# Attention stage of a dense-attention and mixture-of-experts kernel: one padded 128-partition transfer a round for queries, keys and values, with the pooled values turned by TensorE

### Which function is being tuned?

```python
def _attn_ref(q, k, v):                       # (4, 8, 576, 64)
    B, H, S, D = q.shape
    factor, Sd, scale = 4, S // 4, 1.0 / np.sqrt(D)
    q_d = q.reshape(B, H, Sd, factor, D).mean(axis=3)
    k_d = k.reshape(B, H, Sd, factor, D).mean(axis=3)
    v_d = v.reshape(B, H, Sd, factor, D).mean(axis=3)
    out_d = sm_attn(q_d, k_d, v_d)            # softmax attention
    out_up = np.repeat(out_d, factor, axis=2)
    mask = np.abs(pos[:, None] - pos[None, :]) < factor
    scores = np.where(mask, scale * q @ k.T, -1e9)
    out_local = softmax(scores) @ v
    return out_up + out_local
# then x = _moe_ref(x, ...); return _moe2_ref(x, ...)
```

### Which lines change?

Queries, values (channels on partitions) and keys in two versions, one for each head with zeros in the other head's partitions and at the edges, come from one host-made array, `spans`, of 4 x 587 elements for each of 128 partitions. The three transfers of queries and keys and the one of raw values become one. The zeroing on VectorE goes. GpSimd pools all four parts with two additions in place of six, now with zeros among them. The pooled scores are two matmuls over 128 rows and 288 columns in place of four over 64 rows and 144 columns. The pooled values now have their channels on partitions, so TensorE transposes them (two transposes a round), in a shared bank, and ScalarE copies them out. The windowed values come as before.

```diff
-NQK, NVW, NVR, NQP, NVP, NSM, NPL, NPT, WARM = 3, 3, 3, 2, 3, 3, 2, 2, 4
+NIN, NVW, NQP, NVP, NSM, NPL, NPT, WARM = 3, 3, 2, 3, 3, 2, 2, 4
+VALUE, QUERY, KEY = 0, 1, 2
@@ attention_plan: order of the shared banks
+        if r < PAIRS:
+            takers.append(("value", r))
         if 0 <= r - V_LAG < PAIRS:
             takers.extend([("pooled", r - V_LAG, hd) for hd in range(2)])
@@ sync
-            e.dma_start(qk[n][:, 0, 0:S], q_d[i, :, :]).then_inc(qk_in[n].sem, 16)
-            for hd in range(2):
-                rr = slice(DH * hd, DH * (hd + 1))
-                e.dma_start(qk[n][rr, 1 + hd, EDGE:EDGE + S], k_d[i, rr, :]).then_inc(qk_in[n].sem, 16)
-            e.dma_start(vraw[:, i % NVR, :, :, :], vpool_d[i, :, :, :, :]).then_inc(vraw_in[i % NVR].sem, 16)
+        def load_spans(i):
+            n = i % NIN
+            if i >= NIN:
+                on.wait_ge(scored, i - NIN)
+                on.wait_ge(halved, i - NIN)
+            e.dma_start(spans[n], in_d[i, :, :, :]).then_inc(spans_in[n].sem, 16)
@@ gpsimd
+        def pool_spans(i):
+            n = i % NIN
+            on.wait_ge(spans_in[n], i)
             if i:
-                on.wait_ge(v_pooled, i - 1)
+                on.wait_ge(pooled_made, i - 1)
+            src = spans[n][:, :, EDGE:EDGE + S].rearrange("p a (g j) -> p a g j", j=POOL)
+            e.tensor_tensor(half[:, :, :, :], src[:, :, :, 0:2], src[:, :, :, 2:4], ALU.add).then_inc(halved.sem, 1)
+            on.wait_ge(halved, i)
             if i >= NQP:
                 on.wait_ge(pscored, i - NQP)
+                on.wait_ge(v_turned, i - NQP)
+            e.tensor_tensor(pooled[:, i % NQP, :, :], half[:, :, :, 0], half[:, :, :, 1],
+                            ALU.add).then_inc(pooled_made.sem, 1)
@@ scalar, at the start of round r, before turn_pooled(r - 2)
+        def copy_values(i):
+            on.wait_ge(v_turned, i)
+            if i >= NVP:
+                on.wait_ge(pv_done, i - NVP)
+            e.activation(v_pool[:, i % NVP, :, :],
+                         shared_bank(("value", i))[0:SPH, 0:2 * P].rearrange("p (a d) -> p a d", a=2),
+                         ACT.Copy).then_inc(v_copied.sem, 1)
@@ vector
-        zero_edges(qk2)
...
-        zero_edges(qk1)
@@ tensor
             for m in range(2):
-                for hd in range(2):
-                    rr = slice(DH * hd, DH * (hd + 1))
-                    got = e.matmul(bank[POOLED[hd]][0:SPH, SP * m:SP * (m + 1)],
-                                   qk_pool[rr, i % NQP, 0, SPH * m:SPH * (m + 1)], qk_pool[rr, i % NQP, 1, :],
-                                   start=True, stop=True)
+                got = e.matmul(bank[POOLED[m]][0:SPH, 0:2 * SP].rearrange("p (h k) -> p h k", h=2),
+                               pooled[:, i % NQP, QUERY, SPH * m:SPH * (m + 1)], pooled[:, i % NQP, KEY:KEY + 2, :],
+                               start=True, stop=True)
+        def turn_values(i):
+            b = take_bank(("value", i))
+            for kh in range(2):
+                got = e.transpose(b[0:SPH, P * kh:P * (kh + 1)], pooled[:, i % NQP, VALUE, SPH * kh:SPH * (kh + 1)],
+                                  ident[:, :])
+            got.then_inc(v_turned.sem, 1)
@@ tensor, in each round
                 scores(r)
+                turn_values(r)
```

More of the change, by code:

```diff
@@ L134, in dense_plan, with program @@
     return plan
-def program(nc, q_d, k_d, vwin_d, vpool_d, wts_d, phi_d, gate_d, ident_d, sel_d, mask_d, out_d):
+def program(nc, in_d, vwin_d, wts_d, phi_d, gate_d, ident_d, sel_d, mask_d, out_d):
     F32, F32R, BF16 = mybir.dt.float32, mybir.dt.float32r, mybir.dt.bfloat16
@@ L157, in program @@
     first = ExitStack()
-    qk2 = sb(first, "qk2", [P, 2, 3, KAT])
+    in_a = sb(first, "in_a", [P, 1, 4, KAT])
+    v_pool = sb(first, "v_pool", [SPH, NVP, 2, P])
     first.close()
@@ L165, in program @@
     prob = sb(whole, "prob", [P, TT + 1, E + 1])
-    assert N + KT * P + P + D + (TT + 1) * (E + 1) >= 2 * 3 * KAT
+    assert N + KT * P + P + D + (TT + 1) * (E + 1) >= 4 * KAT + NVP * 2 * P
     ring2 = sb(whole, "ring2", [P, 2, UNIT])
@@ L187, in program @@
     ident_b = sb(attn, "ident_b", [P, P], BF16)
-    qk1 = sb(attn, "qk1", [P, 1, 3, KAT])
+    in_b = sb(attn, "in_b", [P, 2, 4, KAT])
     vwin = sb(attn, "vwin", [P, NVW, NB, P])
[L190 to L194, removed]
+    half = sb(attn, "half", [P, 4, SP, 2])
+    pooled = sb(attn, "pooled", [P, NQP, 4, SP])
     pl = sb(attn, "pl", [P, NPL, 2 * NB, BK])
@@ L200, in program @@
     attn.close()
-    qk = [qk2[:, 0, :, :], qk2[:, 1, :, :], qk1[:, 0, :, :]]
+    spans = [in_a[:, 0, :, :], in_b[:, 0, :, :], in_b[:, 1, :, :]]
     local_stat, pooled_stat = stat[:, :, :, 0:2 * NB], stat[0:SPH, :, :, 2 * NB:]
@@ L251, in program @@
     mask_in = mark("mask", ["mask"], 16)
-    qk_in = [mark(f"qk{n}", [(i, a) for i in range(n, PAIRS, NQK) for a in range(3)], 16) for n in range(NQK)]
+    spans_in = [mark(f"spans{n}", range(n, PAIRS, NIN), 16) for n in range(NIN)]
     vwin_in = [mark(f"vwin{n}", range(n, PAIRS, NVW), 16) for n in range(NVW)]
-    vraw_in = [mark(f"vraw{n}", range(n, PAIRS, NVR), 16) for n in range(NVR)]
     unit_in = [mark(f"weights{n}", [u for u in range(2 * SOFT) if UNIT_SLOT[u] == n], 16) for n in range(len(slots))]
@@ L259, in program @@
     pscored = mark("pscored", range(PAIRS))
+    v_turned = mark("values_turned", range(PAIRS))
     turned = mark("turned", [(i, hd) for i in range(PAIRS) for hd in range(2)])
@@ L267, in program @@
     ones_set = mark("ones", ["busy", "ones"])
-    qk_zero = mark("qk_zero", [(tile, n) for tile in range(2) for n in range(7)])
     mask_made = mark("mask_made", ["ident", "mask"])
@@ L283, in program @@
     up_made = mark("up", range(PAIRS))
+    v_copied = mark("pooled_values", range(PAIRS))
     x_copied = mark("x_copied", cuts)
@@ L288, in program @@
     stat_set = mark("stat_set", ["set"])
-    qk_halved = mark("qk_halved", [(i, a) for i in range(PAIRS) for a in range(3)])
-    qk_pooled = mark("qk_pooled", range(PAIRS))
+    halved = mark("halved", range(PAIRS))
+    pooled_made = mark("pooled", range(PAIRS))
     dprob = mark("pooled_prob", range(PAIRS))
     lprob = mark("local_prob", range(PAIRS))
-    v_halved = mark("v_halved", range(PAIRS))
-    v_pooled = mark("v_pooled", range(PAIRS))
     hid_zero = mark("hidden_zero", ["zero"])
@@ L357, in bank_given_back @@
         kind, *of = job
-        return {"pooled": lambda: (pdT_copied, tuple(of)),
+        return {"pooled": lambda: (pdT_copied, tuple(of)), "value": lambda: (v_copied, of[0]),
                 "x": lambda: (x_copied, tuple(of)), "part": lambda: (part_copied, tuple(of)),
@@ L385, in sync @@
         on = Once(e)
[L387 to L392, removed]
-            e.dma_start(qk[n][:, 0, 0:S], q_d[i, :, :]).then_inc(qk_in[n].sem, 16)
-            for hd in range(2):
-                rr = slice(DH * hd, DH * (hd + 1))
-                e.dma_start(qk[n][rr, 1 + hd, EDGE:EDGE + S], k_d[i, rr, :]).then_inc(qk_in[n].sem, 16)
-        def load_vraw(i):
-            if i >= NVR:
-                on.wait_ge(v_pooled, i - NVR)
-            e.dma_start(vraw[:, i % NVR, :, :, :], vpool_d[i, :, :, :, :]).then_inc(vraw_in[i % NVR].sem, 16)
+        def load_spans(i):
[4 more added lines that the diff above has]
+            e.dma_start(spans[n], in_d[i, :, :, :]).then_inc(spans_in[n].sem, 16)
         def load_vwin(i):
@@ L407, in load_vwin @@
             e.dma_start(vwin[:, m, :, :], vwin_d[i, :, :, :]).then_inc(vwin_in[m].sem, 16)
-        load_qk(0)
+        load_spans(0)
         e.dma_start(ident[:], ident_d).then_inc(ident_in.sem, 16)
         e.dma_start(mask[:, :], mask_d).then_inc(mask_in.sem, 16)
-        load_qk(1)
-        load_vraw(0)
+        load_spans(1)
         load_vwin(0)
-        load_qk(2)
+        load_spans(2)
         for i in range(1, 3):
-            load_vraw(i)
             load_vwin(i)
@@ L422, in sync @@
             if r + 3 < PAIRS:
-                load_qk(r + 3)
-                load_vraw(r + 3)
+                load_spans(r + 3)
             if 3 <= r + 1 < PAIRS:
@@ L449, in gpsimd @@
         on = Once(e)
-        def pool_qk(i):
-            n = i % NQK
-            on.wait_ge(qk_in[n], (i, 2))
+        def pool_spans(i):
+            n = i % NIN
+            on.wait_ge(spans_in[n], i)
             if i:
[L455 to L463, removed]
+                on.wait_ge(pooled_made, i - 1)
+            src = spans[n][:, :, EDGE:EDGE + S].rearrange("p a (g j) -> p a g j", j=POOL)
+            e.tensor_tensor(half[:, :, :, :], src[:, :, :, 0:2], src[:, :, :, 2:4], ALU.add).then_inc(halved.sem, 1)
+            on.wait_ge(halved, i)
             if i >= NQP:
                 on.wait_ge(pscored, i - NQP)
[L466 to L471, removed]
-                on.wait_ge(v_pooled, i - 1)
[L473 to L479, removed]
+                on.wait_ge(v_turned, i - NQP)
```

(58 more changed lines are left out.)

### What does the profiler show before the change?

How to read it: one execution, slowest core, us unless ns; L and a number is a source line. 1 busy time by engine, 2 the same in 40 slices (tenths; PEclk the granted TensorE clock), 3 DMA queues, 4 the chain that set the end, 5 groups by cost and what they waited for, 6 DMA issues and landing times.

```text
span 1101.5 us, 15124 instructions
## 1 busy us (share of the span) xinstructions
PE 1062.8 (96%) x6347; PEld 822.2 (75%) x6347; DVE 500.5 (45%) x874; ACT 334.3 (30%) x742; POOL 143.6 (13%) x155
## 2 busy tenths in 40 slices
PE   7888788999999999999999999999999999999998
PEld 4656543678788878887888788878887888788887
DVE  7888731673444344433443344334433443344331
ACT  4666521521232223212321232223212321232210
POOL 5966311100020002000200020001000100011000
PEclk8998899899999999999999999999999999999999
DMA  9999599600201020102020202020201020000111
GB/s 210 258 262 293 197 405 427 238 1 0 77 16 61 1 77 7 70 1 77 1 77 1 77 1 77 1 76 1 77 1 62 15 77 1 1 0 31 47 48 48
DMA packets 16499, 93.50 MB, mean 85 GB/s; under 512 B 2352, under 2 KB 2736, under 8 KB 12336
## 3 DMA queue, kind: packets, MB, share of 16 engines
q1 hardware_dynamic: 15568, 79.96, 21.3%
q10 hardware_dynamic: 864, 12.58, 3.4%
HBM read 87.82 MB, written 4.72 MB: 84 GB/s over the span
## 4 chain that ended last, share of the span: by engine, by line
PE 86%; DVE 7%; DMA 4%; ACT 2%; SPq 1%; issue 1%; POOL 0%; DVEq 0%; POOLq 0%
PE banks L1287 24%; PE banks L1289 24%; PE banks L1288 24%; PE banks L1249 6%; DMA ring<-in_wts 2%; PE banks L1231 1%; DMA qk<-in_k 1%; DVE plT L745 1%; DVE xT L756 1%; PE banks L1120 1%; PE banks L1166 1%; ACT pd L559 1%; PE banks L1186 1%; DVE stat L719 1%; PE banks L1066 1%
## 5 line engine op out<-in xcount | busy, mean ns | idle before, releaser
L1287 PE MATMUL banks<-w_hi,h_hi 128*128 128x512 f32 x1152 | 457.0, 397 | 0.0
L1289 PE MATMUL banks<-w_hi,h_lo 128*128 128x512 f32 x1152 | 452.2, 393 | 0.0
L1288 PE MATMUL banks<-w_lo,h_hi 128*128 128x512 f32 x1152 | 449.9, 391 | 0.0
L932 DVE SCALAR_TENSOR_TENSOR h_lo<-banks,h_hi 128x512 fp32r<-128x512 f32 (+1 forms) x320 | 203.9, 638 | 472.6 <-ACT h_hi L673 472.5
L673 ACT ACTIVATE h_hi<-banks 128x512 fp32r<-128x512 f32 (+1 forms) x320 | 177.7, 556 | 607.9 <-PE banks L1249 607.9
L1287 PEld LDWEIGHTS banks<-w_hi,h_hi 128*128 128x128 f32 x1152 | 216.9, 188 | 57.7 <-issue 11.7
L1289 PEld LDWEIGHTS banks<-w_hi,h_lo 128*128 128x128 f32 x1152 | 216.5, 188 | 51.4
L1288 PEld LDWEIGHTS banks<-w_lo,h_hi 128*128 128x128 f32 x1152 | 217.0, 188 | 46.7
L511 POOL TENSOR_TENSOR w_lo<-ring,w_hi 128x512 fp32r<-128x512 f32 x32 | 49.6, 1567 | 767.6 <-ACT w_hi L666 767.2
L1249 PE MATMUL banks<-cT,tst 128*128 128x512 f32 (+1 forms) x320 | 121.3, 381 | 0.7 <-DVE h_lo L932 0.6
L956 DVE SCALAR_TENSOR_TENSOR acc<-banks,prob,acc 128x512 f32<-128x512 f32 x126 | 93.6, 743 | 18.2 <-PE banks L1289 18.2
(11 more groups left out here) (149 smaller groups left out, 561.7 us busy)
## 6 DMA issues: line engine op xcount, KB each, us to landing
ring<-in_wts SPq DMA_DIRECT2D x16, 2048.0 KB, 7.7
ring4b<-in_wts SPq DMA_DIRECT2D x6, 2048.0 KB, 17.2
ring4a<-in_wts ACTq DMA_DIRECT2D x4, 2048.0 KB, 13.6
ring4a<-in_wts SPq DMA_DIRECT2D x4, 2048.0 KB, 12.1
vwin<-in_vwin SPq DMA_DIRECT2D x16, 384.0 KB, 9.6
qk<-in_q SPq DMA_DIRECT2D x16, 288.0 KB, 7.5
qk<-in_k SPq DMA_DIRECT2D x32, 144.0 KB, 8.5
vraw<-in_vpool SPq DMA_DIRECT2D x16, 288.0 KB
```

The lines of the kernel that those rows point to most:

```text
L932: e.scalar_tensor_tensor(out=h_lo[:, g % 2, f, 0:w], in0=z_bank(g, f)[:, 0:w], scalar=0.0, in1=h_hi[:, g % 2, f, 0:w], op0=ALU.max, op1=AL ...
L1287: e.matmul(b[:, :], h_hi[:, g % 2, f, tile], w2_hi[:, f, :], start=(f == 0), stop=False)
L1288: e.matmul(b[:, :], h_hi[:, g % 2, f, tile], w2_lo[:, f, :], start=False, stop=False)
L1289: got = e.matmul(b[:, :], h_lo[:, g % 2, f, tile], w2_hi[:, f, :], start=False, stop=(f == FT - 1))
```

### How long did it take before?

| | us |
|---|---|
| timed, median of three | 1106.38 |
| profiled execution, its own time | 1103.26 |
| its span | 1101.5 |
| PE busy | 1062.8 (96%) |
| DVE busy | 500.5 (45%) |
| ACT busy | 334.3 (30%) |
| POOL busy | 143.6 (13%) |

### Did it help?

Change in run time: -0.71%.

After the change the kernel takes 1097.81 us (median of five runs, 1096.28 to 1100.53), before it 1105.64 us (1101.52 to 1106.4). The ratio is 0.9929, 95% interval 0.9908 to 0.9949: about 8 us faster. The trace therefore shows where time moves, and the timed runs say how much.

What follows compares the result with a forecast made beforehand. VectorE was taken to pace the attention rounds, with data waits only in the first four. Transfers -0.6, pooling +1.2, zeroing -1 and added work +1 summed to +0.6 us: 1107 us, range 1101 to 1115.

Steps and rivals of the forecast that it cites:

- The term for the transfers: Start of attention: long rows load in about 3.2 us against 3.6 for today's four transfers; counted as -0.6 us.
- the sum: Whole kernel: -0.6 us transfers, +1.2 pooling, -1 zeroing, +1 added TensorE and ScalarE work, giving +0.6 us.
- VectorE sets the pace of an ordinary round, at about 7 us: Attention rounds, 80 to 87 us: VectorE busy 6.04 of 7 us, TensorE 5.97, ScalarE 5.72, GpSimd 5.45.
- The small rows are what holds the queues at 194 GB/s; rows of 9.4 KB run near 421: Input transfers: small rows move 194 GB/s at share 0.92; 9.4 KB rows should come near the weights' 421 GB/s.
- A load takes 3.2 us in place of 3.6: First rounds: one merged load against four transfers, so the fourth round's data land within 1 us of today.
- Data are waited for only in the first four rounds: Start of attention: only these rounds wait; the chain holds 13.14 us of a key transfer landing at 25.85 us.
- Pooling costs 1.2 us more at the start: GpSimd, first rounds: landing to pooled takes 4.0 us instead of 2.75, at 2.4 ns an element; +1.2 us.
- The pooled matmuls cost the same: TensorE, each round: pooled matmuls stay at 1.26 us, with only about 0.5 us of transposes added.
- The zeroing on VectorE, some 4.5 us, gives 1 us: VectorE at the start: some 4.5 us of zeroing goes, but ahead of the wait for data; counted as -1 us.
- The strongest other side: First rounds come 4 us earlier through better-filled queues and lighter GpSimd freeing VectorE: 1102 us; faster by over 0.2% given 0.29.

### Why was the prediction wrong?

The forecast was no change, 1107 us with a range from 1101 to 1115; the kernel took 1097.81 us against 1105.64, 8 us less and below the range. Two steps failed. The term for the transfers, -0.6 us, was mis-sized, because the slow queues were put down to short rows. And the sum had no term at all for rounds behind the fourth, because no wait for data shows there.

**The main cause of the gain is that every input transfer of a round now covers all 128 partitions.** Before, each round brought keys in two transfers of 64 partitions and raw values in one of 72. With those, the queues moved 235 GB/s at a share of 0.97 in the first 20 us; after, they moved 402 GB/s. The number that isolates it: 288 KB a round more, in the changed kernel, took it to 1114.57 us over 72 partitions and to 1099.19 us over 128. And the kernel before, with queries and keys in one 128-partition transfer and no zeroing, took 1104.24 us with raw values still over 72 partitions and 1097.17 us with the same bytes over 128, which is all of the gain with none of the new work on TensorE and ScalarE.

The packet records show how a narrow transfer slows its neighbours. The windowed values come in rows of 3072 bytes over 128 partitions in every kernel. In the first 140 us such a row took 172 ns in the median before and 121 after. It took 166 ns with queries and keys merged, 121 with the raw values over 128 partitions too, 160 with the 288 KB over 72 partitions added to the changed kernel, and 121 with them over 128. So most of the harm to these rows was done by the transfer over 72 partitions. No run had the 64-partition transfers alone, and why 72 partitions slow the rows is not shown.

The Trainium skill, page "SBUF — State Buffer", section "Door 1: The DMA port swizzle", states that partitions 0 to 63 reach only eight of the sixteen ports through which transfers enter SBUF. This case agrees in direction: 235 GB/s with the 64- and 72-partition transfers, 334 with the 64-partition ones gone, 387 with both gone; no run timed one such transfer by itself. The Trainium skill, page "DMA: Bandwidth & Descriptors", section "Rules for kernel authors", advises one 128-partition transfer in place of two to disjoint halves. By that rule the merge of queries and keys would gain, and with the zeroing gone as well it did, 0.3% with an interval from 0.9943 to 0.9999.

Point by point:

- *VectorE sets the pace of an ordinary round, at about 7 us.* Right. A round with no wait, such as 4 to 5 (counted from 0), took 6.5 us before (37.98 to 44.51) and 6.4 after (36.63 to 43.05). The lighter GpSimd bought nothing there: 4.15 us a round (2.17 + 1.15 + 0.83) in place of 5.5.
- *The small rows are what holds the queues at 194 GB/s; rows of 9.4 KB run near 421.* The rate came out (402 GB/s), the reason did not. With the changed transfer cut into rows of 2348 bytes the queues still moved 376 GB/s and the kernel took 1099.26 us. Because the row's length was blamed, only the merged transfers were expected to speed up.
- *A load takes 3.2 us in place of 3.6, so the fourth round's data land within 1 us of today: -0.6 us.* This term was mis-sized. It does not follow from its own figures either: 0.88 MB in 3.6 us is 246 GB/s, and at the 194 GB/s that were named the transfers take 4.5 us, 1.3 more than 3.2. Before, the data landed at 25.85 us, after a wait of GpSimd of 5.3 us. After, their transfer was issued at 10.23 us and took 9.9, so they landed at about 20.1, and GpSimd began on them at 22.83 us without waiting. Everything queued with the narrow transfers, the windowed values too, had been slowed: from issue to landing those took 9.6 us in the median before and 7.4 after. In the profiled pair round 2 to 3 became 2.6 us shorter and round 3 to 4 1.35. The size of this part varies between executions: in the trace of the kernel before with the transposes added, whose transfers are those of before, round 2 to 3 took 6.56 us, not 9.74.
- *Data are waited for only in the first four rounds; behind them the sum has no term.* This step failed too. From 20 to 110 us the queues stood at a share of 0.97 before, and no wait on data showed. The loss took another form: TensorE stopped for 1.15 us in a group of matmuls at 65 us and went on at a clock between full and half speed (0.66 from 65 to 70 us); that round took 9.55 us, after the change 7.28. The round at 98 us took 9.00 us, after the change 7.88 at a clock of 1.00. Together 3.4 us. In the second of these rounds the clock was 0.50 from 98 to 103 us with no unexplained stop ahead of it; TensorE had waited 2.02 us for ScalarE until 95.33 us, after the change 1.08 us. That this part comes from the transfers is not shown: with the merged transfer and raw values over 128 partitions TensorE also waited 2.02 us there, and its clock fell from 89.9 to 93.3 us.
- *Pooling costs 1.2 us more at the start.* From the start of the first addition it took 3.4 us (6.04 to 9.47) against 2.95, so 0.5 us more: the long addition takes 1.9 ns an element, not 2.4. But the first maximum came 2.8 us later (12.36 us against 9.59), for a reason that the sum did not have. VectorE's copy of the identity matrix, ahead of the mask that TensorE waits for, takes 0.60 us before and 2.07 after, where it ends 0.08 us behind GpSimd's long addition (6.04 to 8.21 us). In the four traces with the long addition this copy takes 2.03 to 2.10 us, in the four with short ones 0.56 to 0.60. Before, then after:

```profile
5.52 0.60 DVE L826 CAST ident_b<-ident 128x128 bf16<-128x128 f32 x1 [1.71 <-DMA ident<-in_ident]
...
6.22 2.07 DVE L796 CAST ident_b<-ident 128x128 bf16<-128x128 f32 x1 [5.08 <-DMA ident<-in_ident]
```

- *The pooled matmuls cost the same.* They did not: at full clock four records over 288 columns took 1.16 us a round, eight over 144 columns on 64 rows 0.71. With the transposes' 0.38 us TensorE has 0.8 us more in each round. It fits beside VectorE's time: the transposes and their copy, added to the kernel before, gave 1102.84 us, no loss. The pooled matmuls were not tried alone.
- *The zeroing on VectorE, some 4.5 us, gives 1 us.* It took about 3.6 us and gave nothing that shows: with queries and keys merged and the zeroing gone, the first maximum started at 9.82 us, before at 9.59.
- *The strongest other side was 1102 us, from first rounds 4 us earlier, by the long rows.* The number was nearer than the forecast, the reason was not. The data came 5.7 us earlier, but rounds 0 to 3 were no earlier, and short rows kept the gain (1099.26 us).

**Why TensorE stops can be read from the traces: it waits for its own instructions.** In the eight traces, from 3 to 141 us, there are eight stops of over 0.5 us with nothing visible to wait for: 0.77 and 1.15 us in the kernel before; 0.99 and 1.42 with queries and keys merged; 3.08 and 0.87 with the transposes added; 0.57 with the raw values over 128 partitions; 0.58 with 288 KB over 72 partitions added. Each comes behind exactly 1473, 1729 or 1985 of TensorE's matmuls and weight loads, places that lie 256 instructions apart. And each ends 1.27 to 1.53 us after a packet of 16 KB on the instruction queue has landed. In the changed kernel the packets for these three places had landed 3.2 to 3.8 us ahead, and nothing stopped. The packet of the longest stop lies inside it (53.11 to 54.45 us, the stop from 52.81 to 55.89):

```profile
DMA packets 272, 0.69 MB, mean 222 GB/s; under 512 B 36, under 2 KB 36, under 8 KB 271
...
q8 instruction: 1, 0.02, 2.7%
```

The packet of the stop at 65 us in the kernel before landed at 64.57 us, 0.35 us ahead of the stop and 1.49 ahead of its end. The Trainium skill, page "Runtime: NRT & Kernel Launch", section "Instruction fetch mechanics", states that an engine's instructions are refilled in 16 KiB blocks of 256 instructions by transfers of their own, at a cost that is mostly hidden. The traces agree with the size and the spacing; the cost was up to 3.08 us here.

That crowded queues made the packets late fits the same records. At both stops of the kernel before the packet began 6.2 us after TensorE had passed the place 256 instructions earlier, at the longest stop 8.5; in the changed kernel 3.8 and 2.5 us at the same two places, and 3.8 and 3.4 with 288 KB more a round over 128 partitions. This is argued from timing, as no run changed the fetch alone, and the 0.57 us stop, with the packet begun after 5.5 us, came without any narrow transfer. The split of the 8 us between late data, stops and clock is open too, since one profile of each kernel holds only its own stops.

### What carries over to other kernels?

Give every transfer all 128 partitions, by another layout of the same bytes or even by padding: here 5.1 MB more moved, and 8 us were saved. Look first at a transfer over part of the partitions, such as 72: the same bytes laid over 128 gave 7 us (1104.24 to 1097.17). Judge the queues by the rate at a full share, not by the share: 235 GB/s at 0.97 next to 421 GB/s elsewhere in the same trace was the sign. A queue at a share of 1 can cost time even where no wait on data shows; look for engines that stop for nothing visible, hold the stop against the packets of the instruction queue, and look for a lower clock behind it. A long addition on GpSimd can hold up VectorE: here a copy of 0.60 us took 2.07.

### What did the runs show of the hardware that was not expected?

- Rows of 2348 bytes moved 376 GB/s over 128 partitions, close to the 402 of rows of 9392.
- 288 KB a round over 72 partitions cost 15.4 us more than the same bytes over 128 (1114.57 and 1099.19 us), with the rate of the first 20 us down from 399 to 349 GB/s.
- Rows of 3072 bytes of another transfer, over 128 partitions, took 172 ns in the median beside transfers over 64 and 72 partitions, 166 beside the one over 72, and 121 beside none.
- TensorE stopped for up to 3.08 us in the middle of a group of 48 matmuls with nothing visible to wait for, and the clock from 50 to 60 us was 0.73. All eight such stops of over 0.5 us lie at places 256 TensorE instructions apart and end 1.27 to 1.53 us after a 16 KB packet of the instruction queue has landed.
- VectorE's copy of 128x128 elements took 2.03 to 2.10 us in the four traces in which one GpSimd addition of about 2.1 us ran beside it, and 0.56 to 0.60 us in the four with short additions.
